# Attention output made token-major, scaled per token row and turned by TensorE; levels of both batches joined

**Trace summary.** How to read it: one execution, slowest core, us unless ns; L and a number is a source line. 1 busy time by engine, 2 the same in 40 slices (tenths; PEclk the granted TensorE clock), 3 DMA queues, 4 the chain that set the end, 5 groups by cost and what they waited for, 6 DMA issues and landing times.

```text
span 594.3 us, 14295 instructions
## 1 busy us (share of the span) xinstructions
PE 566.2 (95%) x6164; PEld 504.0 (85%) x6164; DVE 287.8 (48%) x536; ACT 247.7 (42%) x538; POOL 109.1 (18%) x131
## 2 busy tenths in 40 slices
PE   5688978999999999999999999999999999999997
PEld 5477877889998998999889999888888888888885
DVE  3869658763675368447835468322232122321211
ACT  3263685447536552754285457311133221232222
POOL 4625402262047006501600000000000000000000
PEclk8579999999999999999999999999999999999999
DMA  9134262101110201020000920000001000010001
GB/s 258 58 96 132 82 167 63 34 4 50 42 34 2 66 28 36 14 75 7 3 1 8 366 113 2 1 0 1 0 1 53 1 0 1 0 54 0 1 1 54
DMA packets 10671, 28.38 MB, mean 48 GB/s; under 512 B 1840, under 2 KB 4848, under 8 KB 9840
## 3 DMA queue, kind: packets, MB, share of 16 engines
q1 hardware_dynamic: 10208, 26.88, 14.4%
q10 hardware_dynamic: 400, 0.58, 0.4%
HBM read 24.51 MB, written 2.36 MB: 45 GB/s over the span
## 4 chain that ended last, share of the span: by engine, by line
PE 81%; DVE 9%; ACT 5%; issue 3%; DMA 1%; POOL 1%; ACTq 0%; DVEq 0%
PE o_ps L921 9%; PE v_ps L921 8%; PE g_ps L921 8%; PE g_ps L922 8%; PE v_ps L922 8%; PE v_ps L923 8%; PE g_ps L923 8%; PE o_ps L922 8%; PE o_ps L923 8%; PE a_ps L839 3%; DVE w_lo L341 2%; PE y_ps L893 2%; DVE arena L669 2%; PE a_ps L847 2%; DMA arena<-r_t 1%
## 5 line engine op out<-in xcount | busy, mean ns | idle before, releaser
L781 DVE TENSOR_TENSOR hid<-v_ps,hid 128x256 f32<-128x256 f32 (+1 forms) x108 | 55.6, 514 | 199.5 <-PE v_ps L923 179.6
L627 ACT ACTIVATE h_hi<-hid 128x256 fp32r<-128x256 f32 (+1 forms) x108 | 52.6, 487 | 158.1 <-DVE hid L781 157.9
L921 PE MATMUL o_ps<-h_hi,w_hi 128*128 128x256 f32 (+1 forms) x324 | 107.1, 331 | 3.3 <-DVE w_lo L341 2.7
L921 PE MATMUL g_ps<-x_hi,w_hi 128*128 128x256 f32 (+1 forms) x324 | 107.0, 330 | 0.9 <-DVE w_lo L341 0.9
L611 ACT ACTIVATE hid<-g_ps 128x256 f32<-128x256 f32 (+1 forms) x108 | 49.1, 455 | 139.9 <-PE g_ps L923 139.3
L921 PE MATMUL v_ps<-x_hi,w_hi 128*128 128x256 f32 (+1 forms) x324 | 106.3, 328 | 0.4 <-DVE hid L781 0.4
L922 PE MATMUL g_ps<-x_lo,w_hi 128*128 128x256 f32 (+1 forms) x324 | 103.0, 318 | 0.0
L922 PE MATMUL v_ps<-x_lo,w_hi 128*128 128x256 f32 (+1 forms) x324 | 103.0, 318 | 0.0
L922 PE MATMUL o_ps<-h_lo,w_hi 128*128 128x256 f32 (+1 forms) x324 | 103.0, 318 | 0.0
L923 PE MATMUL o_ps<-h_hi,w_lo 128*128 128x256 f32 (+1 forms) x324 | 103.0, 318 | 0.0
L923 PE MATMUL g_ps<-x_hi,w_lo 128*128 128x256 f32 (+1 forms) x324 | 102.9, 318 | 0.0
(11 more groups left out here) (67 smaller groups left out, 637.7 us busy)
## 6 DMA issues: line engine op xcount, KB each, us to landing
x<-wts SPq DMA_DIRECT2D x18, 384.0 KB, 6.0
arena<-wts SPq DMA_DIRECT2D x6, 1152.0 KB, 12.2
arena<-w_t SPq DMA_DIRECT2D x6, 448.0 KB, 4.1
arena<-r_t SPq DMA_DIRECT2D x12, 192.0 KB, 3.4
arena<-v_s SPq DMA_DIRECT2D x6, 384.0 KB, 3.4
arena<-k_t SPq DMA_DIRECT2D x5, 448.0 KB, 3.7
out<-x SPq DMA_DIRECT2D x4, 384.0 KB, 3.4
out<-x SPq DMA_DIRECT2D x3, 256.0 KB, 2.2
```

What stands on the lines that cost most here:

```text
L627: nc.scalar.activation(h_part(i, h_hi), hid[:, i % 2, 0:width(n)], ACT.Copy)\
L781: nc.vector.tensor_tensor(both, v_ps[:, 0:width(n)], both, ALU.mult).then_inc(hid_done, 1)
L921: nc.tensor.matmul(o, w_hi[w][:, f], hi, start=start, stop=False)
```

**Old kernel.**

| | before |
|---|---|
| median time of 3 runs (lowest to highest) | 595.64 us (595.53 to 595.71) |
| the profiled execution: its own time, its span | 596.14 us, 594.3 us |
| TensorE (PE) busy, share of the span | 566.2 us, 95% |
| VectorE (DVE) busy | 287.8 us, 48% |
| ScalarE (ACT) busy | 247.7 us, 42% |
| GpSimd (POOL) busy | 109.1 us, 18% |
| mean granted TensorE clock | 0.976 of full speed |

**Task.**

```python
for t in range(S):                       # attention, per batch and head
    y[t]  = r[t] @ (state + outer(u * k[t], v[t]))
    state = w[t][:, None] * state + outer(k[t], v[t])

x = y as (tokens 1536, features 384)
x = x / sqrt(mean(x * x, axis=-1) + 1e-6) * rms_g
x = (silu(x @ w_gate) * (x @ w_val)) @ w_out      # 384 -> 1536 -> 384
out = ((x @ w_a) * (x @ w_b)) @ w_out2            # 384 -> 1536 -> 384
```

**Change tried.** Attend now makes the output with tokens on the partitions: the stationary operands are the attention matrix and r, the moving ones v and the state. A token's mean square is then the accumulated sum of one ScalarE Square over the row; GpSimd takes its power of -0.5, VectorE does a Newton step on one column, and ScalarE scales the rows while it copies them to SBUF. TensorE turns the result by three transposes per batch, and the split into high and low parts reads the turned PSUM bank and multiplies by the norm's gain. The repacking DMAs, the sums, and the matmul with ones are gone, and so is the feature order. In chunk 0 each batch has an own output bank, and the state product moves into item 0. Both batches' levels stand in one slot, every second slot; the other parts are placed anew. Four early low-part splits move to slots 12 to 15.

```diff
-LEVEL_AT = 0
-LEVEL_END = LEVEL_AT + 2 * NL
-R_FLAT_AT = (13, 14)
-DIAG_AT = (12, 14)
-ATTEND_AT = (16, 18)
-K_TOKEN_AT = (17, 19)
-SUM_AT = (18, 21)
-STATE_AT = 25
-FIRST_STATE = 32
-MEAN_AT, MS_AT, NEWTON_AT, NORM_AT = 23, 24, 26, 28
-SPLIT_AT = 29
+STEADY = dict(level=0, diag=(12, 14), r_flat=(13, 14), attend=(16, 20), square=(16, 20), k_token=(16, 16),
+              kt_copy=(17, 18), rstd=(17, 21), y_copy=(18, 22), state=20, s_update=21, turn=(25, 25), split=26)
+FIRST = dict(level=0, diag=(9, 13), r_flat=(13, 14), attend=(16, 17), square=(16, 17), k_token=(18, 18),
+             kt_copy=(18, 25), rstd=(17, 18), y_copy=(19, 20), state=None, s_update=None, turn=(20, 21), split=22)
+SECOND = dict(STEADY, level=1)
-WARM_FIRST, WARM_BETWEEN = 12, 14
+WARM_FIRST, WARM_TURN, WARM_BETWEEN = 12, 8, 5
-EARLY_LO = (17, 19, 22, 32)
+EARLY_LO = (12, 13, 14, 15)
...
+        def level_at(q, k):
+            li = (k - plan(q)["level"]) // B
+            return li if plan(q)["level"] + B * li == k and 0 <= li < NL else None
+        def state_of(q, k, part):
+            if plan(q)[part] == k and q < NQ - 1:
+                return q
+            return 0 if q == 1 and k == 0 else None
+        def y_bank(q, c):
+            return (o_ps[0] if q == 0 and c else y_ps)[:, 0:DM]
+        def turned_x(q, k):
+            bank = (o_ps[1:] if q == 0 else a_ps)[k % 2]
+            return bank[:, k // 2 * N:(k // 2 + 1) * N]
...
-            def repack(q):
-                sp.wait_ge(y_copied, chunk_n(q, B - 1))
-                for c in range(KD):
-                    for half in range(2):
-                        src = ROWB * half + 16 * c
-                        dst = ROWB * half + D
-                        sp.dma_start(xr[dst:dst + 16, c, :], y3[src:src + 16, :])\
-                          .then_inc(repacked[c], 16)
...
+            def inverse_root(q, c):
+                pool.wait_ge(mean_done, chunk_n(q, c))
+                nc.gpsimd.tensor_tensor(root[:, c:c + 1], mean[:, c:c + 1], minus_half[:], ALU.pow)\
+                  .then_inc(root_done, 1)
...
+                    nc.scalar.activation(yy[:, c], y_bank(q, c), ACT.Square, accum_out=square_sum[:, c:c + 1])\
+                      .then_inc(squared, 1)
...
+                    act.wait_ge(rstd_done, chunk_n(q, c))
+                    nc.scalar.activation(yy[:, c], y_bank(q, c), ACT.Copy, scale=rstd[:, c:c + 1])\
+                      .then_inc(y_copied, 1)
...
+            def row_scale(q, c):
+                dve.wait_ge(squared, chunk_n(q, c))
+                m, y, t, total = (a[:, c:c + 1] for a in (mean, root, newton, square_sum))
+                nc.vector.tensor_scalar(m, total, 1.0 / DM, EPS, ALU.mult, ALU.add).then_inc(mean_done, 1)
+                dve.wait_ge(root_done, chunk_n(q, c))
+                link(nc.vector.scalar_tensor_tensor(t, m, -0.5, y, ALU.mult, ALU.mult))
+                link(nc.vector.tensor_tensor(t, t, y, ALU.mult))
+                nc.vector.scalar_tensor_tensor(rstd[:, c:c + 1], t, 1.5, y, ALU.add, ALU.mult)\
+                  .then_inc(rstd_done, 1)
...
-                                            ident[0:ROWS, 0:ROWS], start=True, stop=True)
+                                            ident[0:ROWS, 0:ROWS], start=True, stop=True, is_transpose=True)
...
-                for p in range(PAIRS):
-                    o = y_ps[:, p * C:(p + 1) * C]
-                    if q:
-                        for rows in (slice(0, ROWB), HALF[1]):
-                            nc.tensor.matmul(o[rows], st[:, c, p, rows], r_flat[:, c * PAIRS + p, :],
-                                             start=True, stop=False)
-                    for half, rows in enumerate(HALF):
-                        h = 2 * p + half
-                        last = nc.tensor.matmul(o[rows], vv[:, c, h * D:(h + 1) * D], amat[:, c, h, :],
-                                                start=q == 0, stop=True)
+                y = y_bank(q, c)
+                for p in range(PAIRS):
+                    if q:
+                        pair = y[:, 2 * p * D:(2 * p + 2) * D].rearrange("p (h e) -> p h e", h=2)
+                        nc.tensor.matmul(pair, r_flat[:, c * PAIRS + p, :], st[:, c, p, :, 0:D],
+                                         start=True, stop=False)
+                    for h in (2 * p, 2 * p + 1):
+                        cols = slice(h * D, (h + 1) * D)
+                        last = nc.tensor.matmul(y[:, cols], amat[:, c, h, :], vv[:, c, cols],
+                                                start=q == 0,
+                                                stop=q == 0 or h % 2 == 1)
...
-            def mean_square(q):
...
+            def turn(q, c):
+                pe.wait_ge(y_copied, chunk_n(q, c))
+                if 0 < q < NQ - 1:
+                    pe.wait_ge(s_upd, chunk_n(q, B - 1))
+                for k in range(KD):
+                    last = nc.tensor.matmul(turned_x(q, k)[:, c * C:(c + 1) * C], yy[:, c, k * P:(k + 1) * P],
+                                            ident, start=True, stop=True, is_transpose=True)
+                last.then_inc(turned, 1)
...
             for k in range(SLOTS):
+                if k == FIRST["turn"][0]:
+                    keep_warm(WARM_TURN)
                 attention(0, k)
             keep_warm(WARM_BETWEEN)
```

More of the change, by code:

```diff
@@ L82 @@
 EPS = 1e-6
-def feature_order():
-    order = np.zeros((KD, P), np.int64)
-    for c in range(KD):
-        for half in range(2):
[L90 to L93, removed]
 def weight_step(s):
@@ L185, in build @@
         ones = sb("ones", [P, C])
+        square_sum = sb("square_sum", [P, B])
+        mean = sb("mean", [P, B])
+        root = sb("root", [P, B])
+        newton = sb("newton", [P, B])
+        rstd = sb("rstd", [P, B])
+        minus_half = sb("minus_half", [P, 1])
         gcol = sb("gcol", [P, KD])
@@ L206, in build @@
         ktok = place["kt"].rearrange("p (c g d) -> p c g d", c=B, g=PAIRS)
[L207 to L211, removed]
+        yy = place["y"].rearrange("p (c f) -> p c f", c=B)
+        st = place["st"][0:ROWS].rearrange("p (c g h e) -> p c g h e", c=B, g=PAIRS, h=2)
         raw1 = x2[:, :, :].rearrange("p k t -> p (k t)")
@@ L233, in build @@
         lev_done, kt_done, u_done = sem("lev_done"), sem("kt_done"), sem("u_done")
-        y_done, ms_done = sem("y_done"), sem("ms_done")
+        y_done, turned = sem("y_done"), sem("turned")
         r_upd, own_put, masked = sem("r_upd"), sem("own_put"), sem("masked")
         s_upd = sem("s_upd")
-        r_flat_done, ms_read, root_done = sem("r_flat_done"), sem("ms_read"), sem("root_done")
+        r_flat_done, rstd_done = sem("r_flat_done"), sem("rstd_done")
+        mean_done, root_done = sem("mean_done"), sem("root_done")
         kt_copied, y_copied = sem("kt_copied"), sem("y_copied")
@@ L240, in build @@
         diag_copied = sem("diag_copied")
-        repacked = [sem(f"repacked{c}") for c in range(KD)]
-        squared, sq_summed = sem("squared"), sem("sq_summed")
-        xn_done = sem("xn_done")
+        squared = sem("squared")
         xhi_done, xlo_done = sem("xhi_done"), sem("xlo_done")
@@ L263, in masked_n, with plan, at_slot @@
             return (q * NM + li) * B + c + 1
-        def at_slot(k, slots):
-            return slots.index(k) if k in slots else None
+        def plan(q):
+            return (FIRST, SECOND, STEADY)[min(q, 2)]
+        def at_slot(q, k, part):
+            return [c for c in range(B) if plan(q)[part][c] == k]
+        def level_at(q, k):
[10 more added lines that the diff above has]
+            return bank[:, k // 2 * N:(k // 2 + 1) * N]
         def wide_n(q, li, c):
@@ L402, in _ @@
                     load_k(q + 1)
-                repack(q)
                 if q + 1 < NQ:
@@ L436, in _ @@
             nc.gpsimd.memset(place["flat"], 0.0).then_inc(pool_set, 1)
+            nc.gpsimd.memset(minus_half[:], -0.5).then_inc(pool_set, 1)
             def build_tree(q):
@@ L466, in _ @@
                             update_k(q, li, c)
+                for c in range(B):
+                    inverse_root(q, c)
         @block.scalar
@@ L489, in split_hi, with put_wide @@
                 nc.scalar.activation(dst, src, ACT.Copy).then_inc(whi_done, 1)
-            def attention(q, k):
[L492 to L510, removed]
+            def put_wide(q, li, c):
+                L = LEVELS[li]
+                act.wait_ge(lev_done, level_n(q, li, c))
+                if q == 0:
+                    act.wait_ge(pool_set, 3)
+                for s in range(0, C, 2 * L):
+                    t = slice(s + L, s + 2 * L)
+                    for odd in range(2):
+                        first, _ = wide_place(L, s, odd)
+                        src = a_ps[c][first:first + L, 0:H // 2 * L]\
+                            .rearrange("p (g h t) -> p g h t", h=2, t=L)
+                        dst = amat[s:s + L, c].rearrange("p (g two h) t -> p g two h t", two=2, h=2)
```

(192 more changed lines are left out.)

22 lines of the change are left out of this document (2 added, 20 removed).

**Outcome.** New time over old: 1.0108, so slower.

| | before | after |
|---|---|---|
| median | 595.64 us | 602.08 us (5 runs, 600.14 to 605.45) |
| ratio | | 1.0108 (95% interval 1.0078 to 1.0138) |
| the profiled execution: its own time, its span | 596.14 us, 594.3 us | 605.45 us, 603.3 us |
| mean granted TensorE clock | 0.976 | 0.957 |

The kernel became 1.1% slower. The five executions spread over 5.3 us: the three at clocks of 0.957 to 0.959 took 602.0 to 605.5 us, the one at 0.968 took 600.1 us.

The account below looks back on a forecast made before the run. TensorE was taken to bound the kernel from about 95 us on. 16 us over four chunks, less 2 us for stalls, plus 4 us in chunk 0 and 2 us behind it, made 20 us: 575.5 us, range 566 to 586.

Parts of the forecast that it names:

- Attend takes 0.2 us less per batch: Attend in each chunk: fewer columns moved, though a full 128x128 weight is loaded for 48; called unsure, 0.2 us less per batch.
- the 4 us that each chunk was to give: Each of four chunks: fewer insertions, cheaper transposes and attend, about 4 us less per chunk.
- The toll of an insertion: Attention work inserted between feed-forward matmuls: each insertion costs about 0.3 us beside its own work.
- what joining saves: Levels of both batches: 14 become 7 pairs, part of 20 insertions becoming about 10, 3 us less per chunk.
- 2 us over four chunks for such waits: Stalls, since both batches' updates and wide copies land together on VectorE and ScalarE: 2 us taken off the gain.
- The cheaper transposes: Token transposes: from 8 passes of 0.11 us per batch to 4 instructions, perhaps 0.4 us less each.
- the swap of the mean square for the turn: Each chunk: the mean square goes and six turning transposes come; the two cancel.
- the 16 us expected there: Four chunks at about 4 us less each: 16 us, before 2 us off for stalls.
- Chunk 0 ends 4 us earlier: First chunk: transposes between attends, DMA repack, sums and wide Newton steps fall away, about 4 us earlier.
- 2 us less in the first item: Item behind chunk 0: bound partly by weight splits, later weight loads wait for the state product; only 2 us counted.
- The late weight stream that was feared: Later weight loads now wait for the state product; a late stream was part of the slower case of 600 us.
- The way named for a slower end: Paired updates or GpSimd's power miss each next insertion, 0.4 us on some 60, plus late weights: 600 us; slower 0.07.

**Why the prediction was wrong.**

The forecast was 575.5 us, 20 us faster, in a range of 566 to 586 us; the kernel took 602.08 us, 6.4 us slower than before. The main cause is the new attend. Each of its float32 matmuls is recorded as two passes, and each pass loads 128 weight columns, which costs about 0.11 us at 2.4 GHz, whether it then moves 48 or 96 columns. (Passes that load 48 columns are cheaper: the state product's 32 take 0.85 us.) One attend takes 2.69 us instead of 1.90 us. Letting one matmul of 96 columns stand for two of 48, which leaves out a third of the loads and moves as many columns (and leaves out the odd heads' own attention matrix), took the kernel to 593.0 us. The second cause is the order of work in the first feed-forward item: two weight splits stood on ScalarE behind the second batch's Square and on VectorE ahead of the hid product (gate times value, which frees a bank that TensorE needs), so that TensorE waited 4.8 us, and around the end of the wait its clock stood at 1.2 GHz for 6.8 us. In all TensorE was idle in this item for hardly longer than before (10.1 us, before 9.2 us); what is new is 17.0 us at 1.2 GHz in three stretches, of which moving the splits took away this one. Moving those two splits behind the next step took the kernel to 597.4 us, and both edits together to 587.3 us. So neither alone makes up the measured outcome, and their parts add.

Point by point:

- **"Attend takes 0.2 us less per batch" is the step that failed.** The prediction saw that 128x128 weights would be loaded for 48 columns, called the term unsure, and still summed a gain; its only reason was that fewer columns are moved. The trace after shows 0.79 us more per batch, 1.6 us more per chunk, where 0.4 us less was summed: 2.0 of the 4 us that each chunk was to give. The row that could have said it was at hand: the old token transposes, with 128 weight columns and 112 columns moved, took 0.88 us for eight passes, 0.11 us each. The Trainium skill, TensorE: Matmul & The Clock Gate, section LDWEIGHTS (loading the stationary operand), makes a load's time the number of its columns divided by 1.2, in ns, which gives an estimate of 107 ns for 128 columns. With that the trace agrees at 2.4 GHz (2.69 us for 24 passes are 0.112 us each) and not at 1.2 GHz, where a pass in chunk 0 took 0.22 us (3.58 us for 16).
- **The toll of an insertion was read rightly from its rows, what joining saves was not.** Tolls of about 0.3 us, ten times per chunk, were to give 3 us, 2.1 us of it by seven joined level pairs. With the levels of the two batches in slots of their own again (605.0 us) an item is 0.7 to 0.8 us longer, so the pairs gave a third of that in a steady item. The trace after has TensorE waiting for VectorE at the third pair (0.15 and 0.41 us in the item from 173.5 to 229.2 us), and the first attend starts 0.39 us after the last matmul before it (199.98 to 200.37) instead of 0.21 us (192.38 to 192.59); ScalarE's copy of r, which it needs, ends at 200.11 us. The forecast had put 2 us over four chunks for such waits. By the rows of a steady item the attends cost 1.6 us more, the transposes 0.9 to 1.0 us less and the turn 0.2 us more than the mean square; as the item kept its length, joining and its waits together gave 0.7 to 0.8 us, an estimate from these rows, where 2.5 us were summed (3 us less 0.5 for stalls). So this term fell short by nearly as much as the attend.
- **The cheaper transposes and the swap of the mean square for the turn were right**: eight transposes take 0.72 us for both batches where 0.81 to 0.88 us went to each, and the turn's six take 0.66 us, where the mean square's two took 0.43 us. In sum a steady item lasts 55.7 to 55.8 us, as before (55.6 to 55.7), so that of the 16 us expected there nothing came.
- **"Chunk 0 ends 4 us earlier" was wrong by 5.4 us.** It ends 1.4 us later. The attends take 7.0 us instead of 3.85 us at the low clock. The granted clock rose to 2.4 GHz at 43.4 us, before at 36.6 us. With fewer passes in chunk 0 alone it rose at 37.4 us and the first item began at 40.9 us, 4.0 us earlier than with the change, so that the sign of this term hung on the attend, too. The prediction also did not count the eight warming matmuls that the change puts ahead of the turn: the row copies were done at 41.55 us (40.97 + 0.58), the matmuls at 42.74 us. That these 1.2 us were lost was read from the trace and not tried.
- **"2 us less in the first item" was wrong by 9 us**: 72.8 us instead of 65.7 us. The late weight stream that was feared was not the wait. VectorE got to the hid product, for which TensorE waited, only after the two low-part splits, the state update and the row scale. Moving the state update and row scale behind it alone changed nothing (602.5 us): the turn then waited 4.1 us for the state update. With the two splits moved, the item took 65.7 us, the old length, with less idle time and a lower clock than before.
- **The way named for a slower end met the time, 600 us, but not for its reason.** It had 0.4 us lost at each of some 60 insertions, for the paired updates or GpSimd's power. From 118 to 340 us the trace after lists only these waits of TensorE (us in total, times, longest):

```profile
PE a_ps L843 <- DVE diag L696: 2.0, 7, 0.4
PE v_ps L926 <- DVE hid L784: 0.7, 3, 0.2
```

  The waits on GpSimd's power, 0.7 us of VectorE's time each, can stand only behind those for hid, of 0.2 us.

What stays open: in every execution profiled after the change TensorE stands 1.4 to 2.8 us in the second step of the first item for nothing that the profile shows. In five of these seven executions the clock fell to 1.2 GHz for about 3.4 us soon after. No run took this wait away. The low stretch at 80.9 us is absent with fewer passes in all chunks and with the levels apart, and half as long with both edits together; why is open, too.

**What to carry to other kernels.**

Before a product is turned around, price both operands by the load as well as by the columns moved: a float32 pass that loads 128 columns to move 48 is paid for the load, and the old form, with 48 weight columns in two column groups, was the cheaper one although it moved more. When work on a helper engine is regrouped into fewer slots, follow the queue of that engine up to the next product that TensorE needs; moving the last item of a late queue only hands the wait on, the one to move is the first that blocks. A long wait of TensorE can cost more than its length: here the clock stood at half for 6.8 us around the end of a 4.8 us wait, and with the wait gone that stretch was gone. Idle time summed over a stage does not show this; the lengths of the single waits and the granted clock do.

**What the runs showed of the hardware.**

- A pass of float32 matmul with 128 weight columns takes 0.10 to 0.14 us at 2.4 GHz, 0.112 us in the mean of an attend, for 48, 96 and 112 moving columns, and 0.22 us at 1.2 GHz with 48; with weights of 48 and 64 columns in two column groups four passes of 128 moving columns took 0.22 us, and with weights of 48 columns 32 passes of 48 moving columns took 0.85 us.
- In chunk 0 after the change TensorE is recorded as busy without a break from 28.5 us on, and the clock stays at 1.2 GHz until 43.4 us; with half the attend's passes there it reached 2.4 GHz at 37.4 us (fewer passes in chunk 0 alone) and 37.7 us (in all chunks).
- A float32 transpose in the transposing mode is one instruction: eight of 112 columns took 0.72 us, 0.09 us each, where the ordinary matmul with the identity took two passes of 0.10 us (eight in 0.81 us, both by starts). The Trainium skill, TensorE: Matmul & The Clock Gate, section Terms, calls the mode four times faster for float32; here it was 2.2 times (two batches, 1.62 us to 0.72 us), and the measurement decides.
